# Sums of k on TensorE, an earlier rest of x, and the second layer's rests on VectorE

### What is the reference?

```python
batch, n_heads, seq, head_dim = (8, 8, 576, 64)
k_p = k.reshape(B, H, Sp, pool, D).mean(axis=3)        # pool = 8, Sp = 72
v_p = v.reshape(B, H, Sp, pool, D).mean(axis=3)
scores = scale * np.matmul(q, k_p.transpose(0, 1, 3, 2))
attn = softmax(scores)                                  # written out in the reference
x = np.matmul(attn, v_p)                                # -> (4608 tokens, 512)
h = x @ w_in;  x = (h - np.tanh(h)) @ w_out             # w_in 512 x 2048, w_out 2048 x 512
h = x @ w_in;  g = np.where(h >= 1, h, np.where(h <= -1, 0, (h + 1) ** 2 / 4));  out = g @ w_out
```

### Which lines change?

The list of stages moves two entries; heads 4 to 7 of the first batch's k are summed over their 8 tokens by accumulating matmuls with the identity, straight into the PSUM bank and the layout in which the transposed k is wanted; the first block's rests stay as they were, and for all later blocks VectorE forms all seven rests instead of three. Stages that read the counters follow.

```diff
--- before.py
+++ after.py
@@ -121,7 +121,7 @@
         s_ident = sem("s_ident")
         s_wi_hi, s_wi_lo = sem("s_wi_hi"), sem("s_wi_lo")
         s_wo_hi, s_wo_lo = sem("s_wo_hi"), sem("s_wo_lo")
-        s_kp = sem("s_kp")
+        s_kp, s_kq = sem("s_kp"), sem("s_kq")
         s_vp = {e: sem(f"s_vp_{e}") for e in ("gpsimd", "vector")}
         s_kT_ps, s_kT = sem("s_kT_ps"), sem("s_kT")
         s_qT_ps, s_qT = sem("s_qT_ps"), sem("s_qT")
@@ -250,9 +250,11 @@
             at(min(2 * (last + 11 + i // 2 + 2) + 1, 2 * STEPS), "w_sum", i)
 
         then("warm", 26)
-        for h in range(H):
+        for h in range(HH):
             then("pool_k", 0, h)
         then("transpose_q", 0)
+        for h in range(HH, H):
+            then("pool_k", 0, h)
         then("pool_v", 0, 0)
         then("warm", 8)
         then("transpose_k", 0)
@@ -297,9 +299,9 @@
         then("warm", 8)
         then("split_w_out", 0, 1)
         then("split_w_in", 0, 5)
-        then("pool_k", 1, 0)
         then("attend", 3)
         then("split_w_out", 0, 2)
+        then("pool_k", 1, 0)
         for h in range(2):
             then("pool_v", 1, h)
         then("clear_kT")
@@ -320,6 +322,8 @@
 
 
 
+
+        K_BY_TENSOR = {(0, h) for h in range(HH, H)}
         V_BY_VECTOR = {(0, 1), (0, 2)}
         tenant = [None] * (RING + KC)
         landed = [0] * (RING + KC)
@@ -328,6 +332,11 @@
         v_count = {"gpsimd": 0, "vector": 0}
         q_landed = {}
         turn, size = 0, RING
+
+        def k_pooled(b, h):
+            if (b, h) in K_BY_TENSOR:
+                return s_kq, h - HH + 1
+            return s_kp, b * H + h + 1 - (len(K_BY_TENSOR) if b else 0)
 
         starts, last_read = {}, [-1] * (RING + KC)
 
@@ -349,7 +358,7 @@
                 pass
             elif stage == "pool_k":
                 b, h = args
-                settle(stage, args, (s_kp, b * H + h + 1), spare=h if b < 2 and h < KC else None)
+                settle(stage, args, k_pooled(b, h), spare=h if b < 2 and h < KC else None)
             elif stage == "pool_v":
                 b, h = args
                 by = "vector" if args in V_BY_VECTOR else "gpsimd"
@@ -423,6 +432,12 @@
         def loads_until(i):
             return i // WSLOTS - (PROD2 - 1 - i % WSLOTS) // WSLOTS
 
+
+        def rest_done(sblk, r):
+            if sblk:
+                return s_c_lo["vector"], 3 + R7 * (sblk - 1) + r + 1
+            return (s_c_lo["vector"], r + 1) if r < 3 else (s_c_lo["gpsimd"], r - 2)
+
         def raw_part(r):
             return [x_raw[:, 0:2, 0, :], t_mid[:, :, :], x_raw[:, 2:4, 0, :], x_raw[:, 0:2, 1, :], t_mid[:, :, :], None,
                     x_raw[:, 2:4, 1, :]][r]
@@ -529,8 +544,8 @@
             def load_x_raw(sblk):
                 t0 = 2 * HN * sblk
                 if sblk:
-                    e.wait_ge(s_c_lo["vector"], 3 * sblk)
-                    e.wait_ge(s_c_lo["gpsimd"], 4 * sblk)
+                    e.wait_ge(s_c_lo["vector"], 3)
+                    e.wait_ge(*rest_done(sblk - 1, R7 - 1))
                 else:
                     e.wait_ge(s_x_lo, TILES)
                 for m in range(4):
@@ -591,14 +606,24 @@
 
             def transpose_k(b):
                 bank = a_ps[0][:, 1, :]
-                e.wait_ge(s_kp, (b + 1) * H)
+                e.wait_ge(*k_pooled(b, H - 1 if b else HH - 1))
                 if b > 0:
                     e.wait_ge(s_pT[1], k_after(b))
                     if b > 1 and k_after(b) % 2 == 0:
                         e.wait_ge(s_x_lo, k_after(b))
-                for m in range(PAIRS):
+                for m in range(PAIRS if b else PAIRS // 2):
                     i = e.transpose(bank[:, m * SP:(m + 1) * SP], k_pool[b][:, m * P:(m + 1) * P], ident[0:SP, 0:SP])
                 i.then_inc(s_kT_ps, 1)
+
+            def pool_k(b, h):
+                if (b, h) not in K_BY_TENSOR:
+                    return
+                raw, (m, par) = k_raw(b, h), divmod(h, 2)
+                sums = a_ps[0][par * D:(par + 1) * D, 1, m * SP:(m + 1) * SP]
+                e.wait_ge(*k_landed(b, h))
+                for j in range(POOL):
+                    i = e.matmul(sums, raw[0:SP, j * D:(j + 1) * D], ident[0:SP, 0:SP], start=j == 0, stop=j == POOL - 1)
+                i.then_inc(s_kq, 1)
 
             def transpose_q(t):
                 buf, bank = q_raw(t), a_ps[set_of(t)][:, 0, :]
@@ -709,10 +734,8 @@
                     e.wait_ge(s_w2_lo, i + 1)
                 else:
                     e.wait_ge(w_in_slot[i % WSLOTS], 16 * loads_until(i))
-                if j == 0 and r < 3:
-                    e.wait_ge(s_c_lo["vector"], 3 * sblk + r + 1)
-                elif j == 0:
-                    e.wait_ge(s_c_lo["gpsimd"], 4 * sblk + r - 2)
+                if j == 0:
+                    e.wait_ge(*rest_done(sblk, r))
                 if r == 0:
                     e.wait_ge(*((s_h12, g) if g else (s_g, STEPS - 1)))
                 elif r == 1:
@@ -766,7 +789,7 @@
                         elif m == TC - 1:
                             done.then_inc(s_tile, 1)
 
-            part = {"warm": warm, "transpose_k": transpose_k, "transpose_q": transpose_q, "scores": scores,
+            part = {"warm": warm, "pool_k": pool_k, "transpose_k": transpose_k, "transpose_q": transpose_q, "scores": scores,
                     "transpose_p": transpose_p, "attend": attend, "attend_pair": attend_pair, "form_h": form_h,
                     "add_y": add_y}
             e.wait_ge(s_ident, 1)
@@ -936,7 +961,7 @@
                 e.tensor_copy(y2_slot(n), y2_bank(half_t, 1)).then_inc(s_y2_out["vector"], 1)
 
             def x_sum(sblk, r):
-                if r > 2:
+                if r > 2 and sblk == 0:
                     return
                 e.wait_ge(s_c_hi, R7 * sblk + r + 1)
                 e.tensor_tensor(c_lo[:, r, :, :], sum_of(sblk, r), c_hi[:, r, :, :].bitcast(f32),
@@ -1000,14 +1025,19 @@
                     store_y2(sblk - 1, 1)
                 if ends:
                     x_sum(sblk + 1, 0)
+                if j == 0 and sblk:
+                    x_sum(sblk, 4)
                 activate(g, 0)
                 form_u3(g)
                 rest_of_g(g, 0)
                 if ends:
                     x_sum(sblk + 1, 1)
+                if j == 0 and sblk:
+                    x_sum(sblk, 5)
                 form_h21(g)
                 activate(g, 1)
                 if j == 0 and sblk:
+                    x_sum(sblk, 6)
                     store_y2(sblk - 1, 0)
                 form_h22(g)
                 if ends:
@@ -1017,6 +1047,8 @@
                 rest_of_g(g, 1)
                 rest_of_g(g, 2)
                 activate(g, 3)
+                if ends:
+                    x_sum(sblk + 1, 3)
                 if g in (2, 3):
                     split_w_out(1, FC - 4 + g)
             rest_of_g(GROUPS - 1, 3)
@@ -1092,7 +1124,7 @@
                 slot, count, _ = place["split_w_out", (layer, f)]
                 e.wait_ge(loaded[slot], count)
                 if layer == 0 and f >= FC // 2:
-                    e.wait_ge(s_kp, 2 * H)
+                    e.wait_ge(*k_pooled(1, H - 1))
                     e.wait_ge(s_vp["gpsimd"], v_ready[1]["gpsimd"])
                 if layer:
                     e.wait_ge(*y_step_done((NB - 1) * FC + f))
@@ -1299,7 +1331,7 @@
                     form_t(sblk, 3)
                 elif r == 4:
                     form_t(sblk, 4)
-                if r < 3:
+                if r < 3 or sblk:
                     return
                 e.wait_ge(s_c_hi, R7 * sblk + r + 1)
                 e.tensor_tensor(c_lo[:, r, :, :], sum_of(sblk, r), c_hi[:, r, :, :].bitcast(f32),
@@ -1321,7 +1353,7 @@
                 elif n == 3:
                     e.tensor_tensor(b12, b22, b12, ALU.subtract).then_inc(s_t3, 1)
                 else:
-                    e.wait_ge(s_c_lo["vector"], 3 * sblk + 2)
+                    e.wait_ge(*rest_done(sblk, 1))
                     e.tensor_tensor(t_mid[:, :, :], b21, t_mid[:, :, :], ALU.subtract).then_inc(s_t4, 1)
 
             def w_sums(g):
@@ -1369,8 +1401,6 @@
                 if g == 0:
                     add_y(STEPS - 1)
                 if j == 0 and sblk:
-                    for r in (4, 5, 6):
-                        x_sum(sblk, r)
                     store_y2(sblk - 1, 0)
                 if j == 1 and sblk:
                     store_y2(sblk - 1, 1)
@@ -1379,7 +1409,7 @@
                     form_t(sblk + 1, 2)
                     form_t(sblk + 1, 3)
                 if j == GP - 1 and sblk + 1 < SB2:
-                    x_sum(sblk + 1, 3)
+                    form_t(sblk + 1, 4)
             store_y2(SB2 - 1, 0)
 
         block = ctx.enter_context(nc.Block())
```

### Where does the old version spend its time?

One profiled execution on the slowest core, in us unless ns is written; L12 is line 12 of the kernel. 1 busy time (PEld: TensorE's weight loads), 2 busy tenths in 40 slices (PEclk: granted clock), 3 DMA queues, 4 the chain that ended last, 5 costly groups with the idle time before them and its releaser, 6 DMA issues.

```text
span 1710.2 us, 22756 instructions
## 1 busy us (share of the span) xinstructions
PE 1675.4 (98%) x8376; PEld 1426.6 (83%) x8376; DVE 995.4 (58%) x1572; ACT 565.3 (33%) x1039; POOL 332.2 (19%) x413
## 2 busy tenths in 40 slices
PE   7999999999999999999999998999999999999999
PEld 5888888888888888888888897898888888888888
DVE  7665454364454544544355778657657657666664
ACT  3432222222222222222244444334334333333332
POOL 4513012021020020200134655102102202202000
PEclk9999999999999999999999999999999999999999
DMA  7333112021121111210214534533534544543541
GB/s 194 99 81 85 23 52 54 7 76 30 44 57 37 28 47 41 60 35 10 92 44 154 204 136 138 177 117 112 190 116 113 185 112 117 185 117 111 154 117 63
DMA packets 166766, 163.00 MB, mean 95 GB/s; under 512 B 86080, under 2 KB 102464, under 8 KB 166656
## 3 DMA queue, kind: packets, MB, share of 16 engines
q1 hardware_dynamic: 161136, 143.46, 29.5%
q0 software_dynamic: 5520, 18.09, 2.9%
HBM read 127.93 MB, written 33.55 MB: 94 GB/s over the span
## 4 chain that ended last, share of the span: by engine, by line
PE 89%; DVE 5%; issue 3%; ACT 1%; DMA 1%; SPq 0%; POOL 0%; ACTq 0%
PE y_banks L697 8%; PE h_ps L678 8%; PE h_ps L683 8%; PE h_ps L679 8%; PE y_banks L699 8%; PE y_banks L698 8%; PE h_ps L733 6%; PE h_ps L734 6%; PE h_ps L736 6%; PE y_banks L761 5%; PE y_banks L759 5%; PE y_banks L763 4%; DVE r L972 2%; PE a_banks L763 2%; PE a_banks L761 2%
## 5 line engine op out<-in xcount | busy, mean ns | idle before, releaser
L905 DVE TENSOR_TENSOR act_buf<-h_ps,act_buf 128x512 f32<-128x512 f32 x144 | 99.6, 692 | 357.4 <-ACT act_buf L1106 357.4
L733 PE MATMUL h_ps<-c_hi,w_ring 128*128 128x384 f32 x672 | 227.9, 339 | 20.1 <-DVE h L966 8.2
L1106 ACT ACTIVATE act_buf<-h_ps 128x512 f32<-128x512 f32 x144 | 86.4, 600 | 464.7 <-PE h_ps L683 464.5
L697 PE MATMUL y_banks<-g_hi,wo_hi 128*128 128x512 f32 x576 | 229.3, 398 | 0.0
L678 PE MATMUL h_ps<-x_hi,wi_hi 128*128 128x512 f32 x576 | 229.0, 398 | 0.0
L734 PE MATMUL h_ps<-c_hi,w_ring 128*128 128x384 f32 x672 | 226.6, 337 | 0.0
L679 PE MATMUL h_ps<-x_hi,wi_lo 128*128 128x512 f32 x576 | 225.3, 391 | 0.0
L699 PE MATMUL y_banks<-g_hi,wo_lo 128*128 128x512 f32 x576 | 224.8, 390 | 0.0
L698 PE MATMUL y_banks<-g_lo,wo_hi 128*128 128x512 f32 x576 | 224.6, 390 | 0.0
L972 DVE SCALAR_TENSOR_TENSOR r<-r 128x384 f32<-128x384 f32 x192 | 133.8, 697 | 121.5 <-ACT r L1171 121.3
L736 PE MATMUL h_ps<-c_lo,w_ring 128*128 128x384 f32 x672 | 171.8, 336 | 0.0
(11 more groups left out here) (152 smaller groups left out, 2722.3 us busy)
## 6 DMA issues: line engine op xcount, KB each, us to landing
w_ring<-w_sums SPq DMA_DIRECT2D x280, 256.0 KB, 2.6
w_sums<-w_ring SPq DMA_DIRECT2D x56, 256.0 KB, 2.0
x_raw<-x_scratch SPq DMA_DIRECT2D x6, 1536.0 KB, 8.2
ring<-in_moe_w_out SPq DMA_DIRECT2D x32, 256.0 KB
x_scratch<-y_buf POOLq DMA_DIRECT2D x32, 256.0 KB, 2.7
ring<-in_v SPq DMA_DIRECT2D x56, 144.0 KB
ring<-in_q SPq DMA_DIRECT2D x496, 16.0 KB
ring<-in_k SPq DMA_DIRECT2D x52, 144.0 KB
```

What stands on the lines that cost most here:

```text
L697: e.matmul(y_ps[m], wo_hi[:, f, part], hi, start=first, stop=False)
L733: e.matmul(bank, w[:, 0, c, :], c_hi[:, r, c, :], start=opens and c == 0, stop=False, skip_group_check=True)
```

### How fast was the old version?

| | |
|---|---|
| time, median of 3 runs | 1713.51 us (1712.58 to 1713.58) |
| the profiled execution | 1711.95 us, span 1710.2 us |
| TensorE busy | 1675.4 us, 98% |
| VectorE busy | 995.4 us, 58% |
| ScalarE, GpSimd busy | 565.3 us, 332.2 us |
| granted clock of TensorE | 0.998 of full speed, mean |

### What happened to the run time?

Change in run time: -0.7%.

The changed kernel took 1701.43 us (median of 6 runs, 1697.92 to 1702.59) against 1713.20 us before (6 runs in alternation): 0.993 of it, 95% interval 0.9918 to 0.9943, so 11.8 us less. The two profiled executions differ by 9.4 us, 1702.59 against 1711.95.

What follows compares the result with a forecast made beforehand. The prediction took TensorE to run nearly without a break after the first 44 us, so only that front and five second-layer block changes mattered: +1.5 - 3.5 + 1.5 = -0.5, giving 1713.0 us, range 1709.0 to 1717.0.

Steps and rivals of the forecast that it cites:

- nothing is to be won at the rests and their move costs 1.5 us: Second layer's five block changes: no TensorE wait of note is for a rest; moving them to VectorE adds 1.5 us.
- VectorE's load as a cost: Second layer: 3.8 us more VectorE work per block change, about 0.3 us showing each of five times, plus 1.5 us.
- +1.5 for four heads' sums of k on TensorE: Front: summing matmuls, about 4.5 us, queue ahead of k's transposes, which come about 1.5 us later, delaying the softmax chain.
- -3.5 for an earlier fourth rest of x: Front, second batch's means: TensorE's 2.5 us wait for x's fourth rest goes, perhaps one more from an earlier clock rise.
- The strongest way to the other side: Slower: matmuls cost 7 us at low clock, each block change loses 0.8 us more, clock's gain lost: 1720 us; slower 0.16.

### Why was the prediction wrong?

It said 1713.0 us, from 1709.0 to 1717.0, no change at the level of 0.2%; 1701.43 us was measured, 11.8 us less than before.

**Main cause of the outcome.** A rest is what rounding leaves of one of the second layer's sums of x, and the change moved 20 of them from GpSimd to VectorE. In these traces a VectorE instruction that reads two SBUF inputs and begins while a GpSimd tensor_tensor runs ends only 0.4 us after that one. Before, from the change into the third block on, three of GpSimd's four rests, 1.84 us or more each, fell on VectorE's activation steps, and so did t_mid, another GpSimd sum, which the first rest put off. Beside these operations four of the steps took 1.79 to 2.20 us instead of 0.56. VectorE's h and u, which stand behind those steps in its order and which TensorE waits for, came too late. TensorE's waits for them fell from 19.3 to 10.7 us in the profiles. With the rests on VectorE the step into the third to sixth block fell from 17.62 to 15.69 us, that of an ordinary group. With the change of the rests alone the kernel took 1701.01 us against 1713.02; with the rest of the change alone 1712.41; and with idle GpSimd operations in the old places, whose results nobody waits for, the changed kernel took 1712.58.

**The step that failed: that nothing is to be won at the rests and their move costs 1.5 us.** With the move alone the kernel took 12.0 us less. The prediction saw that none of TensorE's waits of note was for a GpSimd rest, only for VectorE's h and u, 8.2 us the largest entry, and took this for proof that GpSimd's rests cost nothing. But the list names who released TensorE, not what had made that engine late. Durations in the trace of before, which the prediction did not use, told it: the same VectorE step of 128x384 values has a median and a far greater maximum. L972 and L974 are the two steps of the activation (duration ns min/median/max, first and last start us).

```profile
L972 DVE SCALAR_TENSOR_TENSOR r<-r x192: 544/559/2199, 926.8 to 1698.0; 128x384 f32<-128x384 f32 x192
...
L974 DVE TENSOR_TENSOR r<-h,r x144: 557/558/2187, 932.3 to 1698.6; 128x384 f32<-128x384 f32 x144
L974 DVE TENSOR_TENSOR r<-h_ps,r x48: 557/557/558, 927.8 to 1688.3; 128x384 f32<-128x384 f32 x48
```

The forms that read two SBUF inputs reach 2.2 us, the one that reads h_ps from PSUM never leaves 0.56. Seven of its 48 overlapped a GpSimd tensor_tensor, and 40 VectorE instructions with an input in h_ps did in all; each took 0.54 to 0.56 us. The Trainium skill, SBUF — State Buffer, Who interferes with whom, says that a VectorE instruction with two SBUF inputs contends with a GpSimd instruction that reads SBUF, that one with at most one SBUF input (outside the two-port modes) does not, and that the port pair the two engines share is an exclusive lock. This case's trace agrees on all three: 0.56 to 1.79 us with two, 0.54 to 0.56 us, unchanged, with one, and an end 0.41 us behind GpSimd's.

**VectorE's load as a cost.** The prediction charged VectorE 3.8 us more work per change of block and let 0.3 us of it show each time. Four rests of 0.95 us are indeed added, but the stretching that goes away is larger: in one change of block three L972 (1.63, 1.23 and 1.23 us over the usual 0.56) and one L974 (1.52) had lost 5.6 us together, of which 1.63 lies beside GpSimd's t_mid, which began only when a rest had ended. VectorE's busy time fell from 995.4 to 984.0 us although it took over 20 rests.

**The front: +1.5 for four heads' sums of k on TensorE, -3.5 for an earlier fourth rest of x.** The sum of the two, -2.0, is not refuted: with this part alone the kernel took 1712.41 us, 0.6 us less, interval -2.9 to +1.2. Its terms were only partly right. The 64 matmul instructions over 72 columns took 3.65 us, not 4.5, and q landed 3 us earlier, so that k's transposes came at 12.27 us, 0.5 us earlier than 12.75, not 1.5 later. The chain of waits of the changed kernel shows where that went:

```profile
7.14 0.66 PE a_banks L634 x4
7.82 3.65 PE a_banks L625 x64
11.49 5.46 DMA ring<-in_q
16.99 0.67 PE y_banks L634 x4
...
44.90 1.07 DVE prob L842
...
47.38 0.60 DVE act_buf L930
```

A later q transfer now waits for a ring buffer that TensorE's sums (L625) free at 11.47 us, lands at 16.95 and holds up the chain of softmax; TensorE starts on the first layer at 40.57 us instead of 38.79 in the two profiles. The wait of 2.5 us for x_lo did vanish, and with it the stretch of 43.3 to 47 us in which the first layer's matmuls over 512 columns had started 0.42 to 0.43 us apart. In the changed kernel they stand 0.23 us apart there, the clock's upper level; that gave back about 1.7 us (estimate from the starts of nine matmuls), where the prediction had 1. But VectorE's sums of k (L842) then stood in front of act_buf, VectorE's h minus tanh(h) of the first layer, TensorE waited 1.8 us for that, and the first product with w_out began at 51.35 us in place of 51.43, so that up to there the front gave next to nothing in these two profiles.

**The strongest way to the other side** was put on the slower side, 1720 us, with sums of k of 7 us on TensorE at the low clock and more loss from VectorE's load. The sums took 3.65 us, and no such loss shows in the steps from block to block. Faster by over 0.2% had a chance of 0.2, but no way to it was named; the one that came was less time in VectorE's stretched steps.

### To carry to other kernels

When TensorE waits for VectorE, ask what stretched VectorE: compare the maximum of each of its instructions with the median, and look for a GpSimd operation that ends just before the long one does. An elementwise operation moved from GpSimd to VectorE can cost VectorE less than it gives back, when VectorE's steps beside it read two SBUF inputs; where it must stay on GpSimd, keep it short (0.83 us did no harm here, 1.47 us cost the whole gain) or put it beside steps that read PSUM. A wait list names the last releaser, so a short list for an engine is no proof that the engine is harmless.

### What did the runs show of the hardware?

- A VectorE instruction with two SBUF inputs that starts while a GpSimd tensor_tensor runs ended 0.40 to 0.44 us after it in the second layer of all six traces, for GpSimd operations of 0.7 to 2.4 us: it took 0.78 us beside one of 0.83, 1.42 beside 1.47, 1.79 beside 1.84. If VectorE's began first it kept its 0.56 us (at 931.67 us before, beside a GpSimd operation that began at 932.02). With one input in PSUM it keeps its 0.55 us.
- GpSimd is held up in turn: the rest that began at 1185.11 us, with a VectorE step beside it, took 2.09 us, those that began before VectorE's step 1.84; the idle operation of half size took 0.83 us alone and 1.43 behind a VectorE rest.
- Behind TensorE's wait of 2.2 us at the second block of the changed kernel's profiled execution, its matmuls over 512 columns started 0.42 us apart instead of 0.23 (the clock's lower level) from 1040.5 to 1043.1 us, and the granted clock of 1036 to 1058 us was 0.92; before, the same stretch had 1.00, although the same wait of 2.2 us stood there. So the wait alone does not account for the fall, and its cause stays open. With the rests alone the step into the second block was 18.82 us, here 19.70.
- Still open: the step from second to third group varies between 15.7 and 18.1 us in the second to fifth block of all six kernels, and is 15.7 in the last, for which no further x is prepared. GpSimd's three sums of the next block's x fall there and stretch VectorE's steps to 2.2 us in the changed kernel too (1206.08 us, for instance), and no kernel without them was tried. These four steps summed to 68.8 us before, 69.4 in the changed kernel and 65.5 in the one with the rests alone, so single profiles differ by some 3 us from this.
